# A fused attention, spectral mixer and gated spatial MLP on one core: new orders for all five queues, and the last projection in two fp32 column halves

## The chip, the cores and the metric

The kernel runs on one core of one Trainium2 chip. The metric is device time in microseconds; the time before is the median of three runs. The trace is one profiled execution. TensorE is called PE, VectorE DVE, ScalarE ACT, GpSimd POOL; SP is the queue that issues every DMA of this kernel.

## What is computed

The reference, for batch 4, 4 heads, 1088 positions and model width 128, cut to what matters:

```python
a, b = einsum(S1, x), einsum(S2, x)               # phi(x): 8 x 8 = 64 products, for q and k
out = (phi(q) @ (phi(k).T @ v)) / (phi(q) @ sum(phi(k)) + 1e-6)      # attention without softmax
u  = x + real(fft(fft(x, axis=1), axis=2))        # x: the heads side by side
un = (u - mean(u)) / sqrt(var(u) + 1e-6)
x2 = u + relu(un @ w_ch1) @ w_ch2
h  = relu(x2 @ w_in); u, v = halves of h          # 512 columns each
vn = (v - mean(v)) / sqrt(var(v) + 1e-6)
gated = u * (w_spatial @ vn + b_spatial)          # w_spatial: 1088 x 1088
y  = gated @ w_out                                # 512 x 128
```

## The kernel before, in words

Everything is kept with the features on the partitions and the positions on the free axis, in three chunks of 384, 352 and 352 columns (`CHUNKS`). The four batches are worked through one after the other, each overlapped with the next: the front of batch b+2 (attention, DFT, first MLP) is mixed into the spatial product of batch b. The fronts of batches 0 and 1 come first of all, and while they run W, the spatial matrix, is loaded and split.

Most large products are taken three times over: a value is split into a rounded part (`_hi`, written by ACT as fp32r) and a rest (`_lo`, by POOL or DVE as value minus rounded part), and `three` (line 1873) adds hi times hi, hi times lo and lo times hi. Some products take the fp32 values as they are (`.bitcast(F32)`); the profile shows an fp32 matmul as two instructions.

The order of the work is written out by hand, one list of calls for each engine: SP's at lines 302 to 343, POOL's at 428 to 570, ACT's at 792 to 1207, DVE's at 1402 to 1692, PE's at 2005 to 2629. An engine works through its list strictly in order; each call begins with the semaphore waits that it needs, so whatever stands behind a waiting call in the same list waits with it.

The names and lines that matter here:
- Loads: `load_k` (227), `load_v` (237; from the second batch on it waits until `kv` of the batch before has read the tile), `load_q` (243), `load_center` (272: w_ch1 and the centering matrix), `load_tables` (277), `load_wi` (282: w_in and w_ch2), `load_ds` (287: the DFT table, 1164.5 KB), `load_w(n)` (254). W comes in nine row blocks of 544 KB through two stage buffers: block n may be issued when POOL has made the rest of block n-2.
- The ring of W: `load_w(n)`, then `round_w(n)` on ACT (574), then three calls of `w_rest_of(n, c)` on POOL (366).
- Attention: `ab` (1741) and `keys` (1706) project q and k, `query` (PE 1761, ACT 610) and `features_q` (DVE 1260) make phi(q), `kv` (1728) and `weights_nd` (DVE 1239) the state, `numden` (1776) numerator and denominator; `den_copy` and `num_copy` (ACT 619, 628) take them out of PSUM, `den_invert` and `divide` (DVE 1273, 1280) divide.
- `keys(1, 0)` on PE waits for the load of k, for `num_copied` to reach 2 (both `num_copy(0, 0)` and `num_copy(0, 1)` on ACT done) and for all six `features_q` of batch 0.
- DFT: `fold_even`, `fold_odd` (DVE 1288, 1296), `dft_over_d`, `dft_over_s` (PE 1792, 1808), `dft_copy`, `sines_copy` (ACT 636, 642), `cos_sin`, `residual` (DVE 1304, 1313).
- First MLP: `u_round`, `square`, `hidden` (ACT), `u_rest`, `raw_rest` (POOL), `center_u`, `variance`, `up`, `down` (PE), `h1_rest`, `add_mlp` (DVE). The first `up` waits for both `raw_rest`, that is for w_ch2's rest too.
- Gated part: `v_half`, `spatial`, `gate_u`, `project` (PE 1911, 1931, 1968, 1984), `gate` (DVE 1389), `g_round` (ACT 746), `g_rest` (POOL 395), `out_copy` (ACT 762), `store` (SP 221).

In the list of ACT before, `round_w(0)` stands between `den_copy(0, 1)` and `den_copy(0, 2)`, ahead of `num_copy(0, 1)`. The last projection, j = 47, does not wait for a split: it multiplies the unsplit gate product `gT` by w_out's rounded part and by its rest, both as fp32, over all 352 columns:

```python
if j == B * NC * K2 - 1:
    pe.wait_ge(gate_done, j + 1)
    for w in wo_sb:
        last = mm(out, w[:, d, :].bitcast(F32), gT[:, j % 2, 0:tn], False, w is wo_sb[1])
```

## Time and profile before

| | us |
|---|---|
| median of 3 runs | 456.67 (456.37 to 458.96) |
| the profiled execution, its own time | 457.29 |
| its span in the trace | 455.5 |
| PE busy | 436.9 (96% of the span) |
| DVE, ACT, POOL busy | 217.4, 207.6, 156.5 |
| DMA moved | 17.65 MB, mean 39 GB/s |

The profiled execution took 1.79 us more than its span, and 0.62 us more than the median of the runs. A busy engine is one that executes an instruction; waits for semaphores don't count. Times in the timeline are from the span's start.

### The profile page before, as it was taken

How to read it: one execution, taken by the hardware profiler on the slowest of the kernel's cores; microseconds unless marked ns; L12 is line 12 of the kernel's file. 1: busy time of each engine (PE TensorE's matmuls, PEld its weight loads, DVE VectorE, ACT ScalarE, POOL GpSimd, SP SyncE). 2: the span in 40 equal slices, each digit the busy share in tenths (PEclk: the TensorE clock that was granted, in tenths of full speed). 3: DMA queues.
4: the chain of work that ended last, by engine and by line, in shares of the span. 5: the costliest groups of instructions: out<-in, count | busy, mean ns of one | idle time of the engine just before them, and what ended most of it. 6: DMA issues, size and time to landing. Idle time of an engine off the chain costs nothing.

```text
span 455.5 us, 6697 instructions
## 1 busy us (share of the span) xinstructions
PE 436.9 (96%) x2519; PEld 407.9 (90%) x2519; DVE 217.4 (48%) x483; ACT 207.6 (46%) x457; POOL 156.5 (34%) x160
## 2 busy tenths in 40 slices
PE   7959978799999999999999999999999999999997
PEld 5648857699999999999999899999999999999996
DVE  3563688979533444666524364474621027411100
ACT  3645796765432633754441452665422235423121
POOL 3226653563330022652260110563312414533220
PEclk9979999999999999999999999999999999999999
DMA  8943151010010003000010000000000000000000
GB/s 277 274 169 92 58 168 33 1 49 3 8 45 1 0 1 118 17 1 17 1 52 19 0 1 17 2 0 17 0 1 17 2 17 0 1 16 19 0 17 16
DMA packets 7772, 17.65 MB, mean 39 GB/s; under 512 B 736, under 2 KB 3936, under 8 KB 7650
## 3 DMA queue, kind: packets, MB, share of 16 engines
q1 hardware_dynamic: 7740, 17.23, 11.9%
q8 instruction: 20, 0.33, 0.3%
q14 instruction: 12, 0.09, 0.1%
HBM read 15.00 MB, written 2.23 MB: 38 GB/s over the span
## 4 chain that ended last, share of the span: by engine, by line
PE 90%; ACT 3%; DMA 2%; issue 2%; POOL 1%; DVE 1%; SPq 1%; DVEq 0%; ACTq 0%
PE spatial L1698 52%; PE hidden L1698 20%; PE front L1698 18%; DMA stream<-qT 1%; DMA stage<-wT 1%; POOL w_lo L370 1%; POOL u_lo L379 0%; POOL v_lo L421 0%; ACT w_hi L578 0%; ACT w_ta L582 0%; ACT stream L633 0%; ACT w_tb L581 0%; ACT stream L634 0%; ACT early_next L625 0%; SPq L233 0%
## 5 line engine op out<-in xcount | busy, mean ns | idle before, releaser
L1698 PE MATMUL spatial<-w_hi,v_hi 128*128 128x352 f32 (+1 forms) x384 | 128.9, 336 | 0.1
L1698 PE MATMUL spatial<-w_lo,v_hi 128*128 128x352 f32 (+1 forms) x384 | 125.7, 327 | 0.0
L1698 PE MATMUL spatial<-w_hi,v_lo 128*128 128x352 f32 (+1 forms) x384 | 125.6, 327 | 0.0
L400 POOL TENSOR_TENSOR g_lo<-late,g_hi 128x352 fp32r<-128x352 f32 (+1 forms) x47 | 45.7, 977 | 170.4 <-ACT g_hi L751 170.4
L1399 DVE TENSOR_TENSOR late<-spatial,late 128x352 f32<-128x352 f32 (+1 forms) x48 | 25.6, 534 | 105.3 <-PE spatial L1698 67.4
L1698 PEld LDWEIGHTS spatial<-w_hi,v_hi 128*128 128x128 f32 x384 | 72.1, 188 | 2.5 <-DVE late L1399 0.5
L1698 PEld LDWEIGHTS spatial<-w_lo,v_hi 128*128 128x128 f32 x384 | 72.1, 188 | 1.8
L1698 PEld LDWEIGHTS spatial<-w_hi,v_lo 128*128 128x128 f32 x384 | 72.1, 188 | 0.0
L421 POOL TENSOR_TENSOR v_lo<-vn,v_hi 128x512 fp32r<-128x512 f32 x32 | 41.6, 1304 | 58.5 <-ACT v_hi L739 58.5
L751 ACT ACTIVATE g_hi<-late 128x352 fp32r<-128x352 f32 (+1 forms) x47 | 23.3, 504 | 41.6 <-DVE late L1399 41.6
L760 ACT ACTIVATE late<-hidden 128x352 f32<-128x352 f32 (+1 forms) x40 | 18.6, 465 | 35.0 <-PE hidden L1698 30.7
L1359 DVE SCALAR_TENSOR_TENSOR h_lo<-front,h_hi 128x352 fp32r<-128x352 f32 (+1 forms) x48 | 24.8, 529 | 19.5 <-ACT h_hi L692 19.2
L692 ACT ACTIVATE h_hi<-front 128x352 fp32r<-128x352 f32 (+1 forms) x48 | 22.3, 471 | 22.7 <-PE hidden L1698 12.5
L1378 DVE BATCH_NORM_STATS2 bst<-vn 128x6 f32<-128x512 f32 x36 | 24.6, 684 | 15.0 <-ACT vn L720 14.9
L370 POOL TENSOR_TENSOR w_lo<-stage,w_hi 128x352 fp32r<-128x352 f32 (+1 forms) x24 | 22.3, 956 | 18.1 <-ACT w_hi L578 18.1
L720 ACT ACTIVATE vn<-hidden 128x512 f32<-128x512 f32 x32 | 19.0, 594 | 18.5 <-PE hidden L1698 14.1
L1386 DVE TENSOR_SCALAR vn<-vn,mv,vr 128x512 f32<-128x512 f32 x36 | 25.1, 698 | 1.3
L739 ACT ACTIVATE v_hi<-vn 128x512 fp32r<-128x512 f32 x32 | 20.0, 627 | 4.8 <-DVE vn L1386 4.7
L1698 PE MATMUL hidden<-h_hi,w_hi 128*128 128x352 f32 (+1 forms) x48 | 16.8, 350 | 1.2 <-DVE h_lo L1359 1.2
L1698 PE MATMUL front<-u_hi,w_hi 128*128 128x352 f32 (+1 forms) x48 | 16.5, 343 | 1.3 <-DVE h_lo L1359 1.3
L1698 PE MATMUL front<-ds_sb,early 91*128 91x273 f32 x72 | 17.4, 394 | 0.1
L1698 PEld LDWEIGHTS front<-ds_sb,early 91*128 91x128 f32 x72 | 13.4, 189 | 3.3 <-ACT early L639 0.6
(222 smaller groups left out, 865.3 us busy)
## 6 DMA issues: line engine op xcount, KB each, us to landing
stage<-wT SPq DMA_DIRECT2D x8, 544.0 KB, 3.7
v_sb<-vN SPq DMA_DIRECT2D x4, 576.0 KB, 5.8
stream<-qT SPq DMA_DIRECT2D x3, 544.0 KB, 3.7
out<-o_sb SPq DMA_DIRECT2D x8, 176.0 KB, 1.8
ds_sb<-dft_s SPq DMA_DIRECT2D x1, 1164.5 KB
early<-kT SPq DMA_DIRECT2D x2, 576.0 KB, 3.7
out<-o_sb SPq DMA_DIRECT2D x4, 192.0 KB, 2.1
early_next<-kT SPq DMA_DIRECT2D x1, 576.0 KB, 7.2
```

The costliest lines, as they stand in the source:

```text
L370: pool.tensor_tensor(w_lo[:, n, t0:t0 + tn], stage[n % 2][:, t0:t0 + tn], w_hi[:, n, t0:t0 + tn].bitcast(F32), ALU.subtract).then_inc(w_re ...
L400: pool.tensor_tensor(g_part[1][:, i % 2, 0:tn], gT[:, i % 2, 0:tn], g_part[0][:, i % 2, 0:tn].bitcast(F32), ALU.subtract).then_inc(g_split, 1)
L421: pool.tensor_tensor(v_lo[:, n, :], vn[:, i % 3, :], v_hi[:, n, :].bitcast(F32), ALU.subtract).then_inc(v_ready, 1)
L692: act.activation(h1_part[0][:, k % 2, 0:tn], hidden_bank(k)[:, 0:tn], ACT.Relu).then_inc(h1_rounded, 1)
L720: act.activation(vn[:, i % 3, :], v_bank(n)[:, :], ACT.Relu).then_inc(v_relu, 1)
L739: act.activation(dst, vn[:, i % 3, :], ACT.Copy).then_inc(v_rounded, 1)
L751: act.activation(g_part[0][:, i % 2, 0:tn], gT[:, i % 2, 0:tn], ACT.Copy).then_inc(g_rounded, 1)
L1359: nc.vector.scalar_tensor_tensor(out=h1_part[1][:, k % 2, 0:tn], in0=hidden_bank(k)[:, 0:tn], scalar=0.0, in1=h1_part[0][:, k % 2, 0:tn].b ...
L1378: link(nc.vector.bn_stats(bst[:, i % 2, :], vn[:, i % 3, :]))
L1386: nc.vector.tensor_scalar(vn[:, i % 3, :], vn[:, i % 3, :], mv[:, i % 2, 0:1], vr[:, i % 2, :], ALU.subtract, ALU.mult).then_inc(vn_done, 1)
L1399: nc.vector.tensor_tensor(gT[:, i % 2, 0:tn], s_bank(c, d)[:, 0:tn], u_sb[:, i % 2, 0:tn], ALU.mult).then_inc(gate_done, 1)
L1698: return nc.tensor.matmul(out, lhsT, rhs, start=start, stop=stop)
```

## The change

All five lists are put in another order. Which calls they hold stays the same, but for `load_wo_last` (one new load of 64 KB), `gate_half` and `project_end`, which take the place of the last `gate` and the last `project`. `load_k(0)` is split in its two halves as calls. The core of the diff:

```diff
+        wo_last = sb("wo_last", [P, DM], over="ds_sb")
+        last_cols = ((0, CHUNKS[NC - 1][1] // 2), (CHUNKS[NC - 1][1] // 2, CHUNKS[NC - 1][1]))
...
-            def load_k(b):
+            def load_k(b, half=0):
...
+            def load_wo_last():
+
+                sp.wait_ge(dft_cos, 2 * B)
+                sp.wait_ge(dft_sin, 2 * B)
+                sp.dma_start(wo_last[:], w_out[(K2 - 1) * P:K2 * P, :]).then_inc(ld_last, 16)
...
-                act.wait_ge(g_used, K2 * (i + 1))
+                act.wait_ge(g_used, K2 * (i + 1) + (1 if i == B * NC - 1 else 0))
...
+            def gate_half(half):
+
+                i = B * NC * K2 - 1
+                a, z = last_cols[half]
+                dve.wait_ge(u_relu, i + 1)
+                dve.wait_ge(s_done, i + 1)
+                dve.wait_ge(g_used, i - 1)
+                nc.vector.tensor_tensor(gT[:, i % 2, a:z], s_bank(NC - 1, K2 - 1)[:, a:z], u_sb[:, i % 2, a:z],
+                                        ALU.mult).then_inc(gate_done, 1)
...
+            def project_end(half):
+
+                j = B * NC * K2 - 1
+                a, z = last_cols[half]
+                if half == 0:
+                    pe.wait_ge(ld_last, 16)
+                pe.wait_ge(gate_done, j + 1 + half)
+                mm(XP[1][:, a:z], wo_last[:], gT[:, j % 2, a:z], False, half == 1).then_inc(g_used, 1)
```

The lists, where the prediction speaks of them (before, then after):

```
SP, first loads
  before: wk, k0 (both halves), q0 first part, expand, v0, q0 rest, center, k1, tables,
          wi, q1, ds, w(0), w(1), v1, wo, w(2), ...
  after:  wk, k0 first half, q0 first part, k0 second half, expand, v0, q0 rest, k1, tables,
          q1, center, ds, wi, v1, w(0), w(1), wo, w(2), ...
SP, later
  before: w(7), v2, w(8), b, q2, k2, q3, store(0,0), v3, store(0,1), store(0,2), k3, store(1,0), ...
  after:  w(7), w(8), b, k2, v2, q2, store(0,0), store(0,1), store(0,2), k3, v3, q3, store(1,0),
          store(1,1), store(1,2), wo_last, ...
ACT, from query(0,2,1)
  before: den_copy(0,0), num_copy(0,0), ab_round(1,0), den_copy(0,1), round_w(0), den_copy(0,2),
          num_copy(0,1), query(1,0,0), num_copy(0,2), keys(1,0), keys(1,1), round_w(1), dft_copy(0,0), ...
  after:  den_copy(0,1), num_copy(0,1), ab_round(1,0), den_copy(0,2), query(1,0,0), num_copy(0,2),
          w1_round, raw_round(0), dft_copy(0,0), keys(1,0), dft_copy(0,1), dft_copy(0,2), round_w(0),
          query(1,0,1), keys(1,1), round_w(1), sines_copy(0,0), sines_copy(0,1), ab_round(1,1),
          raw_round(1), query(1,1,0), round_w(2), round_w(3), u_round(0,0), square(0,0), ...
DVE, batch 0 (after)
          den_invert(0,0), features_q(0,2,0), features_q(0,2,1), divide(0,0), den_invert(0,1),
          ab_rest(1,0), divide(0,1), den_invert(0,2), divide(0,2), fold_even(0), fold_odd(0), ...
POOL, first calls
  before: raw_rest(0), w_rest_of(0..2, all), w_rest_of(3,0), w_rest_of(3,1), raw_rest(1), u_rest(0,0), ...
  after:  raw_rest(0), w_rest_of(0..1, all), u_rest(0,0), raw_rest(1), w_rest_of(2, all), ...
PE, from ab(1,0)
  before: ab(1,0), numden(0,2), query(1,0,0), keys(1,0), keys(1,1), center_w1, query(1,0,1),
          dft_over_d(0, 0..2), ...
  after:  ab(1,0), numden(0,2), query(1,0,0), center_w1, keys(1,0), keys(1,1), dft_over_d(0, 0..2),
          query(1,0,1), ...
PE, the end
  before: spatial(3,2,2,8,9), spatial(3,2,3,5,8), project(3,2,1), spatial(3,2,3,8,9),
          project(3,2,2), project(3,2,3)
  after:  spatial(3,2,2,8,9), spatial(3,2,3,5,9), project(3,2,1), project(3,2,2),
          project_end(0), project_end(1)
```

## Rows read from the trace of the kernel before

**Rows 1.** The windows: stretch, its length, busy time (instructions), clock, DMA share, GB/s.
```profile
core 0: us, PE busy (x) PEld busy (x) DVE busy (x) ACT busy (x) POOL busy (x), PEclk, DMA share, GB/s
0.00:23.30 23.30, 19.46 (x96) 14.12 (x96) 11.08 (x22) 11.10 (x24) 6.28 (x14) 1.00 0.92 275
23.30:28.96 5.66, 0.00 (x0) 0.03 (x1) 1.57 (x5) 3.01 (x6) 1.92 (x3) 0.91 0.60 217
28.96:34.70 5.74, 5.74 (x21) 4.71 (x22) 5.63 (x12) 2.80 (x6) 1.10 (x2) 0.50 0.30 97
...
48.50:90.40 41.90, 35.70 (x173) 27.92 (x173) 34.25 (x78) 32.47 (x66) 23.39 (x24) 1.00 0.22 68
...
100.00:440.00 340.00, 339.92 (x2018) 328.45 (x2018) 149.98 (x336) 140.77 (x322) 107.45 (x102) 1.00 0.04 14
```

**Rows 2.** The timeline of PE: start, us, engine line op, shapes, [idle before <- releaser].
```profile
6.67 2.12 PE L1698 MATMUL front<-wk_sb,early 128*128 128x64 f32 x18
...
22.67 0.62 PE L1698 MATMUL spatial<-q_next,expand_r 128*128 128x384 f32 x2
28.96 4.07 PE L1698 MATMUL spatial<-wk_sb,early_next 128*128 128x64 f32 x18 [5.67 <-issue]
...
38.58 5.80 PE L1698 MATMUL front<-ds_sb,early 91*128 91x273 f32 x24
...
90.41 0.34 PE L1698 MATMUL spatial<-w_hi,v_hi 128*128 128x384 f32 x1
```

**Rows 3.** The timeline of ACT, 21 to 29 us.
```profile
21.96 0.46 ACT L626 ACTIVATE early<-spatial 64x352 f32<-64x352 f32 x1
25.85 1.11 ACT L578 ACTIVATE w_hi<-stage 128x1088 fp32r<-128x1088 f32 x1 [3.44 <-DMA stage<-wT]
...
28.41 0.46 ACT L634 ACTIVATE stream<-spatial 64x352 f32<-64x352 f32 x1
```

**Rows 4.** The timeline of DVE, 31 and 41 us.
```profile
31.01 0.72 DVE L1294 TENSOR_TENSOR early<-stream 128x543 f32<-128x543 f32 x1
...
41.65 0.44 DVE L1309 TENSOR_TENSOR early<-front,vn 128x273 f32<-128x273 f32 x1 [1.91 <-PE front L1698]
```

**Rows 5.** The tile stage: count, ns min/median/max, first and last start; last, landing.
```profile
L370 POOL TENSOR_TENSOR w_lo<-stage,w_hi x24: 922/941/1030, 27.0 to 78.5; 128x352 fp32r<-128x352 f32 x16, 128x384 fp32r<-128x384 f32 x8
L578 ACT ACTIVATE w_hi<-stage x8: 1102/1109/1122, 25.9 to 68.2; 128x1088 fp32r<-128x1088 f32 x8
...
DMA to landing us min/median/max: 3.5/3.6/4.0
```

**Rows 6.** The waits of PE, 36 to 100 us: us in total, times, longest.
```profile
PE front L1698 <- DVE h_lo L1359: 1.3, 2, 0.9
PE front L1698 <- POOL u_lo L379: 1.2, 1, 1.2
```

**Rows 7.** The timeline of DVE, 85 us.
```profile
85.05 0.95 DVE L1359 SCALAR_TENSOR_TENSOR h_lo<-front,h_hi 128x352 fp32r<-128x352 f32 x2
```

**Rows 8.** The timeline of SP's DMA issues, 226 us.
```profile
226.97 0.34 SPq L235 DMA_DIRECT2D early<-kT  x1
```

**Rows 9.** The timeline of PE, 231 to 236 us.
```profile
231.96 1.00 PE L1698 MATMUL front<-wk_sb,early 128*128 128x64 f32 x8
...
235.69 0.88 PE L1698 MATMUL spatial<-stream,wk_sb 128*128 128x384 f32 x2
```

**Rows 10.** The timeline of all engines, the last 6 us.
```profile
450.32 0.32 PE L1698 MATMUL spatial<-w_tb,v_tb 128*128 128x352 f32 x1
...
450.73 0.53 DVE L1399 TENSOR_TENSOR late<-spatial,late 128x352 f32<-128x352 f32 x1 [1.70 <-PE spatial L1698]
...
451.31 0.86 PE L1698 MATMUL hidden<-late,wo_hi 128*128 128x352 f32 x2
...
452.01 0.76 PE L1698 MATMUL hidden<-late,wo_lo 128*128 128x352 f32 x2
452.80 0.46 ACT L769 ACTIVATE o_sb<-hidden 128x352 f32<-128x352 f32 x1 [3.24 <-PE hidden L1698]
```

More of the change, by code:

```diff
@@ L337, in _ @@
             store(1, 2)
+            load_wo_last()
             store(2, 0)
@@ L434, in _ @@
             w_rest_of(1, 2)
+            u_rest(0, 0)
+            raw_rest(1)
             w_rest_of(2, 0)
@@ L816, in _ @@
+            raw_round(0)
+            dft_copy(0, 0)
             keys(1, 0)
+            dft_copy(0, 1)
+            dft_copy(0, 2)
+            round_w(0)
+            query(1, 0, 1)
             keys(1, 1)
             round_w(1)
-            dft_copy(0, 0)
-            query(1, 0, 1)
-            dft_copy(0, 1)
-            dft_copy(0, 2)
-            w1_round()
+            sines_copy(0, 0)
+            sines_copy(0, 1)
+            ab_round(1, 1)
+            raw_round(1)
+            query(1, 1, 0)
@@ L839, in _ @@
+            ab_round(1, 2)
             hidden(0, 0, 0)
             hidden(0, 0, 1)
-            ab_round(1, 2)
+            u_round(0, 2)
             den_copy(1, 0)
             num_copy(1, 0)
+            query(1, 2, 0)
             hidden(0, 0, 2)
-            deviation(0, 0)
-            query(1, 2, 0)
-            round_w(5)
             hidden(0, 0, 3)
+            round_w(4)
+            num_copy(1, 1)
             hidden(0, 1, 0)
+            hidden(0, 1, 1)
             query(1, 2, 1)
@@ L851, in _ @@
             den_copy(1, 1)
-            num_copy(1, 1)
-            round_w(6)
-            hidden(0, 1, 1)
-            den_copy(1, 2)
-            x2_round(0, 0)
-            deviation(0, 1)
-            num_copy(1, 2)
-            deviation(0, 2)
-            hidden(0, 1, 2)
-            hidden(0, 1, 3)
-            round_w(7)
-            round_w(8)
+            round_w(5)
+            x2_round(0, 0)
+            den_copy(1, 2)
+            deviation(0, 1)
+            hidden(0, 1, 2)
+            deviation(0, 2)
@@ L2094, in _ @@
-            center_u(1, 2)
-            spatial(0, 0, 3, 0, 2)
+            down(0, 2, 3)
+            spatial(0, 0, 2, 0, 1)
+            spatial(0, 0, 0, 0, 1)
+            spatial(0, 0, 3, 0, 1)
+            center_u(1, 1)
+            spatial(0, 0, 1, 0, 1)
+            center_u(1, 2)
+            variance(1, 0)
+            v_half(0, 4)
+            spatial(0, 0, 1, 1, 2)
+            spatial(0, 0, 0, 1, 2)
+            variance(1, 1)
+            spatial(0, 0, 3, 1, 2)
             spatial(0, 0, 2, 1, 2)
-            variance(1, 1)
@@ L2189, in _ @@
+            spatial(0, 1, 2, 1, 3)
+            query(2, 1, 0)
+            spatial(0, 1, 2, 3, 5)
+            spatial(0, 1, 1, 6, 7)
+            spatial(0, 1, 2, 5, 6)
             gate_u(0, 1, 2)
             query(2, 1, 1)
-            spatial(0, 1, 2, 3, 4)
+            spatial(0, 1, 1, 7, 9)
             gate_u(0, 1, 3)
             ab(2, 2)
-            spatial(0, 1, 2, 4, 9)
+            spatial(0, 1, 2, 6, 7)
+            spatial(0, 1, 3, 0, 1)
+            numden(2, 1)
             query(2, 2, 0)
-            numden(2, 1)
+            project(0, 1, 0)
@@ L2322, in _ @@
             ab(3, 0)
+            gate_u(1, 1, 0)
+            spatial(1, 1, 1, 1, 2)
             spatial(1, 1, 0, 1, 2)
             project(1, 0, 2)
+            query(3, 0, 0)
+            spatial(1, 1, 0, 2, 6)
+            keys(3, 1)
+            query(3, 0, 1)
+            spatial(1, 1, 0, 6, 8)
             project(1, 0, 3)
-            query(3, 0, 0)
-            spatial(1, 1, 0, 2, 5)
-            query(3, 0, 1)
+            kv(3, 0)
+            spatial(1, 1, 0, 8, 9)
+            ab(3, 1)
@@ L2357, in _ @@
-            project(1, 1, 1)
-            spatial(1, 1, 2, 8, 9)
-            numden(3, 2)
-            spatial(1, 1, 3, 5, 6)
-            spatial(1, 2, 0, 0, 4)
-            spatial(1, 1, 3, 6, 9)
+            spatial(1, 1, 2, 0, 5)
+            ab(3, 2)
+            spatial(1, 1, 3, 2, 3)
+            gate_u(1, 1, 3)
+            numden(3, 1)
+            query(3, 2, 0)
+            spatial(1, 1, 3, 3, 5)
+            spatial(1, 1, 2, 5, 6)
+            query(3, 2, 1)
+            project(1, 1, 0)
@@ L2369, in _ @@
             dft_over_d(3, 2)
-            project(1, 1, 3)
-            gate_u(1, 2, 1)
+            spatial(1, 2, 1, 0, 1)
+            spatial(1, 2, 0, 4, 5)
             dft_over_s(3, 0, 1)
@@ L2448, in _ @@
-            spatial(2, 0, 3, 5, 6)
+            up(3, 2, 1)
+            spatial(2, 0, 0, 5, 6)
+            spatial(2, 0, 3, 4, 5)
+            gate_u(2, 0, 0)
+            spatial(2, 0, 0, 6, 7)
+            spatial(2, 0, 1, 3, 4)
+            down(3, 2, 0)
+            up(3, 2, 2)
+            down(3, 2, 1)
+            spatial(2, 0, 1, 4, 5)
+            spatial(2, 0, 2, 5, 6)
+            up(3, 2, 3)
+            spatial(2, 0, 3, 5, 6)
+            spatial(2, 0, 1, 5, 6)
+            down(3, 2, 2)
@@ L2626, in _ @@
             project(3, 2, 1)
-            spatial(3, 2, 3, 8, 9)
             project(3, 2, 2)
-            project(3, 2, 3)
+            project_end(0)
+            project_end(1)
 def dft_tables():
```

1232 lines of the change are left out of this document (599 added, 633 removed).

## The prediction

> **What bounds the kernel now.** First the windows [rows 1]: from 100 to 440 us PE is busy for 339.92 of 340.00 us, so there the kernel is as long as PE's work, and neither an order nor a load can gain. What there is to gain lies before and behind it. PE stood still for 5.66 us from 23.30 to 28.96, and in the next 5.74 us it worked throughout, but at a granted clock of 0.50. From 48.50 to 90.40 it stood still for 41.90 - 35.70 = 6.2 us. DVE and ACT, with 34.25 and 32.47 us, are busy there for about 80% of the time: no engine but PE is full, and the idle time comes from the order in which they serve PE.
>
> Then the timelines, for the cause of the first stop. PE's row at 28.96 says "issue" after 5.67 us [rows 2], so the releaser must be found by the code. `keys(1, 0)` waits for `num_copied` to reach 2. ACT ends the copy at 21.96 at 22.42, stands still for 3.44 us until the first block of W lands, rounds it (1.11 us), and only then takes the copies behind it; the one that ends `num_copy(0, 1)` starts at 28.41 and ends at 28.87 [rows 3], 0.09 us before PE goes on. The wait is that of `round_w(0)` for its load, in front of copies that need no W. The half clock follows the stop.
>
> **Part 1: the first stop goes.** In the new list of ACT `num_copy(0, 1)` stands ahead of `round_w(0)`. I went through the new lists by hand, each call starting at the later of the end of the call before it and of what it waits for. DMA is busy for 0.92 of the first 23.30 us [rows 1], so loads land by the bytes ahead of them: w(0) before was the last of 6060 KB and its rounding began at 25.85 [rows 3]; after, 6636 KB end with it, as v1 (576 KB) goes ahead: 2.1 + 23.75 x 6636/6060 = 28.1 us (2.1 us: about when the bytes start to flow, my estimate). k1 and q1 come earlier in the bytes than before, center later, but still within 3.6 MB, by about 15 us. The first q features are some 0.8 us earlier than before, but `den_invert(0, 0)` on DVE then stands ahead of two `features_q`, so `ab(1, 0)` comes about 0.7 us later than before, and `query(1, 0, 0)` at 23.0 us instead of 22.67 [rows 2]. From there PE has `center_w1` (0.9), the 18 key matmuls (2.1 us as in the first batch at 6.67 [rows 2], where they took 4.07 in the second at half the clock), then `dft_over_d(0, 0)` at 26.3, when DVE has ended `fold_even`: it began at 31.01 before [rows 4], and now at 25.5, behind `divide(0, 2)`. The three `dft_over_d` end at 29.0. `round_w(0)` comes at 29.7 in ACT's list, after w(0) has landed, with 1.6 us to spare.
> Before, the same work was done just ahead of 38.58, where `dft_over_s` starts [rows 2]: 37.9, less 0.35 for one `query` that now stands behind it. The gain is 37.55 - 29.0 = 8.5 us. Checked from the other side: the stop of 5.67 plus half of the 5.74 us at clock 0.50 (2.87) is 8.54.
> The clock's part hangs on the stop being gone. In the 6.2 us of scattered idle time from 48.50 to 90.40 it stayed at 1.00 [rows 1]; the waits that I find after are below 2 us each. The Trainium skill (TensorE: Matmul & The Clock Gate, section "Why this matters for your kernels") says that idle gaps between bursts of matmuls drop the clock to half. By that rule the sum would be the same here, and it would turn against the change only in the rival below in which a new stop as long as the old one appears; the trace agrees, with 0.50 behind a stop of 5.67 us.
>
> **Part 2: from the first DFT to the first spatial product.** Before, this ran from 37.9 to 90.41 [rows 2], with 6.2 us of waits in it, the largest of them for `h1_rest` on DVE and `u_rest` on POOL [rows 6]. The change puts `raw_rest(1)` and `u_rest(0, 0)` ahead of `w_rest(2)`, `w_rest(7, 1..2)` behind `v_rest`, the tail `round_w(7)` and `round_w(8)` behind `dft_copy(1, ..)`. But it doesn't shorten what DVE, ACT and POOL do, and PE now arrives 8.5 us earlier. What is late next is the ring of W: a load lands in 3.6 us (median), a rounding takes 1.11, three rests 3 x 0.94 = 2.8 [rows 5], 7.5 us for two blocks in flight, 3.8 a block. With `w_rest(0)` from 30.8 and `w_rest(1)` to 36.4, w(3) is issued at 36.4 and lands at 40.0 to 40.4; `round_w(3)` stands in front of `u_round(0, 0)` and `square(0, 0)`, which so end at 42.4, as PE comes to `variance(0, 0)` at 42.1: a wait of about 0.5. `raw_rest(1)` ends at 44.3, so the first `up` waits till then (before it ran at 51.7). w(4), behind `w_rest(2)` (44.3 to 47.1), lands at 51 and holds ACT for 0.8 us. Then PE waits about 0.8, 0.9 and 1.1 us for `hidden(0, 1, 0)`, for the copies in front of `numden(1, 2)` and for `deviation(0, 1)`, each behind a rounding of W; 1.9 for `h1_rest(0, 2, 2)`, which stands behind the residual of batch 1 as before (it began at 85.05 [rows 7], and by my walk at 76.0); and 1.1 for `v_rest(0, 0)`. This is 7 us of waits, against 6.2. My walk itself ends 9.8 us ahead of before, but its durations are mostly rounded down: 45.6 us of PE's work and 7 of waits would be 52.6 where it has 50.7. The truth lies between a loss of 0.8 and a gain of 1.3; I take a gain of 0.3. As ends: nothing of the waits goes and each block of W holds PE for half a microsecond more (-3.5); or the waits go but for 1.7 us (+4.5).
>
> **Part 3: 100 to 440 us.** The lists are permuted, the work of PE is the same, and DVE, ACT and POOL are busy for 44%, 41% and 32% [rows 1]: 0. One edit could cost here: k2, v2, q2 are now issued together after `add_mlp(1, 2)`, and k3, v3, q3 after `add_mlp(2, 2)`; before, q was loaded long before. k3 was issued at 226.97 [rows 8], and PE used k at 231.96 and q at 235.69 [rows 9], 5.0 and 8.7 us later. Three loads are 1.74 MB; at the 275 GB/s of [rows 1] 6.3 us, with the 3.6 us of a single one [rows 5] as floor, so q3 lands 5.5 to 8 us after the issue. In the new list of PE `ab(3, 0)` comes some 6.7 us after that issue, so the cost is 0 to 1.3 us for each; I take 0.1 in all. `load_wo_last` is 64 KB in a quiet queue, long before its use: 0.
>
> **Part 4: the end.** The last `spatial` is issued at 450.32; DVE's gate runs from 450.73 for 0.53; the two fp32 products start at 451.31 and 452.01, and ACT's copy at 452.80 [rows 10]. One product over 352 columns occupies 0.70 us (451.31 to 452.01). After, there is one product's work in two halves: 2 x 0.32 = 0.64 instead of 1.4 us; I allow 0.06 for the second weight load. And as the whole of `spatial(3, 2, 3, 5, 9)` comes ahead of `project(3, 2, 1)`, the gate is ready as soon as `project(3, 2, 1)` has been read; PE goes straight from `project(3, 2, 2)`, ending at about 451.21, into the first half: 0.1 us earlier. A half gate: 128x273 took 0.44 [rows 4] and 128x352 0.53, that is 0.33 for 176 columns by the slope, 0.66 for both; the second is ready at about 451.45, and PE needs it at 451.56. Gain 0.7 + 0.1 - 0.06 = 0.75; bounds 0.5 (each half with a full fixed cost) and 0.9.
> The Trainium skill (VectorE: DVE Perf Modes, section "The TRN2 errata") has a fixed cost per instruction, 120 cycles at 0.96 GHz from PSUM, and advises against small tiles. By its formula, an estimate, a half would take 0.31 us and the two 0.62, against 0.49 for the whole; the cut would cost DVE 0.13 us, and the sum above stays as it is, as PE is the later one by 0.1.
>
> **The sum.** 8.5 + 0.3 - 0.1 + 0.75 = 9.45 us off the profiled execution's 457.29 (span 455.5): 447.8, span 446.1. The median of the runs is 0.62 below that execution: 447.2. I forecast 447.2 us.
>
> **The rivals.**
> *More of the waits goes* (0.20). The new order is served without the 7 us that I find, down to 2 or 3: for it speaks that ACT and DVE have 20% of slack there, against it that the ring of W can't be moved by an order. Part 2 is then +4: 443.5.
> *The ring of W binds* (0.15). `round_w(3)` and `round_w(4)` stand in front of u, squares and hidden; if each load lands 1.5 us later than I have it, PE waits 3.5 us more: 451.0.
> *k3, v3, q3 come late* (0.08). The loads together, with 6 us in between: 1 to 3 us, 449.5.
> *The stop isn't `round_w(0)`'s* (0.03). The label was "issue", so the releaser is inferred; if `keys(1, 0)` stood for its load or a bank, only the end and a little more is gained: 454 to 456.
> *Slower than before* (0.02). One mechanism: `load_v(1)` waits for `kv(0, 1)` and now stands in front of w(0) and w(1), and `round_w(3)` stands in front of all of the first MLP. If w(3) lands after 52 us instead of 40.2, 9.5 us of gain are gone, and a stop that long brings half the clock again (2.9 us at 0.50 as in [rows 1]): with w(3) at 53, 460. It decides where `kv(0, 1)` ends: at 14 to 15 us, while DMA still has bytes queued until about 23, it costs nothing; it would have to end after 33.
>
> **Chances and range.** The forecast 0.52. The range is 442.5 to 451.5: the case of more gain and most of the ring's are in it. About 1% is what a measurement of this kernel can tell from no change. Faster by over 1% (below 452.1): 0.95; within 1%: 0.03; slower by over 1%: 0.02.
>
> **What would show it.** Right: no stop of PE above 2 us behind the first loads, clock 1.00 from 20 to 90 us, the first `dft_over_d` at about 26 us; ACT's first rounding of W at about 30, without a wait for its DMA; the first spatial product between 79 and 84; then PE full to the end; `ab(3, 0)` without a wait; one fp32 product's time behind the last gate and ACT's last copy 0.75 us nearer to the last spatial product. Wrong: a stop of PE that ACT's rounding of a block of W ends, a window at 0.50, or a wait for q or k beyond 100 us.

## The result, and the profile after

The changed kernel runs in 451.17 us (median of 4 runs, 449.28 to 453.86) beside 457.25 for the kernel before on the same chip: a ratio of 0.9879 (95% interval 0.9839 to 0.9918). Run again, beside 17 runs of the kernel before, it took 450.20 (6 runs, 448.79 to 451.57) beside 457.22, a ratio of 0.9847 (0.9812 to 0.9882). The profiled execution took 451.33 us, with a span of 449.5, against 457.29 and 455.5: 5.96 us less. I forecast 9.45 us less, 447.2. The time is inside the range, near its upper end; the direction was right and the size was not.

The windows of the profile after; the first three stretches are those of [rows 1], the others are cut where the clock changes, to 0.2 us:

```profile
core 0: us, PE busy (x) PEld busy (x) DVE busy (x) ACT busy (x) POOL busy (x), PEclk, DMA share, GB/s
0.00:23.30 23.30, 19.55 (x94) 15.24 (x94) 11.27 (x23) 11.02 (x25) 3.92 (x13) 1.00 0.92 277
23.30:28.96 5.66, 5.26 (x37) 4.25 (x36) 4.80 (x13) 4.03 (x8) 1.26 (x1) 1.00 0.56 209
28.96:34.70 5.74, 5.41 (x31) 4.11 (x29) 3.32 (x4) 4.63 (x9) 3.94 (x4) 1.00 0.00 0
48.50:78.70 30.20, 26.23 (x137) 22.03 (x136) 26.00 (x63) 24.01 (x46) 17.13 (x19) 1.00 0.31 93
78.70:85.50 6.80, 6.23 (x21) 5.81 (x21) 5.17 (x9) 3.55 (x9) 5.03 (x5) 0.51 0.00 1
85.50:100.00 14.50, 14.50 (x81) 13.78 (x80) 11.20 (x23) 11.76 (x24) 8.93 (x9) 1.00 0.01 2
100.00:440.00 340.00, 339.44 (x2015) 327.95 (x2014) 145.81 (x326) 137.54 (x318) 105.50 (x101) 1.00 0.05 17
```

Where [rows 1] had 5.66 us without a matmul and then 5.74 us at clock 0.50, PE is now busy for 5.26 and 5.41 us at 1.00. But from 78.5 to 85.3 us, a stretch that ran at 1.00 before, the clock is at 0.50 (the window row, which begins and ends 0.2 us later, reads 0.51). The timeline of PE shows both ends of it, beside the rows that answer to [rows 2]:

```profile
21.62 0.88 PE L1719 MATMUL spatial<-stream,wk_sb 128*128 128x384 f32 x2 [1.99 <-DVE early L1280]
...
23.88 0.62 PE L1719 MATMUL spatial<-q_next,expand_r 128*128 128x384 f32 x2 [0.19 <-DVE q_next L1267]
24.34 1.02 PE L1719 MATMUL hidden<-vn,cen_r 128*128 128x512 f32 x2
25.19 2.12 PE L1719 MATMUL spatial<-wk_sb,early_next 128*128 128x64 f32 x18
27.52 1.55 PE L1719 MATMUL front<-cd_sb,early 128*91 128x128 f32 x12 [0.21 <-DVE early L1304]
...
31.12 3.03 PE L1719 MATMUL front<-ds_sb,early 91*128 91x273 f32 x12 [0.33 <-ACT early L649]
...
77.06 0.43 PE L1719 MATMUL hidden<-h_hi,w_hi 128*128 128x352 f32 x1 [1.87 <-DVE h_lo L1369]
...
80.68 0.66 PE L1719 MATMUL spatial<-w_hi,v_hi 128*128 128x384 f32 x1 [0.57 <-POOL v_lo L431]
81.14 0.52 PE L1719 MATMUL spatial<-w_lo,v_hi 128*128 128x384 f32 x1
```

The key products of batch 1 take 2.12 us instead of 4.07, `dft_over_s` starts at 31.12 instead of 38.58, and the first spatial product at 80.68 instead of 90.41. A spatial product over 384 columns then takes 0.52 us instead of 0.34 [rows 2]. The waits of PE from 20 to 100 us, in total, times and longest, as in [rows 6]:

```profile
PE spatial L1719 <- DVE early L1280: 2.0, 1, 2.0
PE hidden L1719 <- DVE h_lo L1369: 1.9, 1, 1.9
PE hidden L1719 <- ACT early L684: 1.2, 1, 1.2
PE spatial L1719 <- DVE early_next L1280: 0.6, 1, 0.6
PE spatial L1719 <- POOL v_lo L431: 0.6, 1, 0.6
```

The first two are `ab(1, 0)` at 21.62 and `down(0, 2, 2)` at 77.06. Between the last `dft_over_d` and the first spatial product PE stands still for 4.86 us:

```profile
30.20:80.68 50.48, 45.62 (x235) 37.23 (x234) 38.90 (x90) 37.57 (x72) 30.32 (x33) 0.98 0.26 78
```

The end, from the timeline of all engines, which answers to [rows 10]:

```profile
444.54 0.32 PE L1719 MATMUL spatial<-w_tb,v_tb 128*128 128x352 f32 x1
444.70 0.32 PE L1719 MATMUL hidden<-g_hi,wo_hi 128*128 128x352 f32 x1
...
445.48 0.59 DVE L1406 TENSOR_TENSOR late<-spatial,late 128x176 f32<-128x176 f32 x2 [1.74 <-PE hidden L1719]
...
445.97 0.83 PE L1719 MATMUL hidden<-late,wo_last 128*128 128x176 f32 x4
446.84 0.46 ACT L779 ACTIVATE o_sb<-hidden 128x352 f32<-128x352 f32 x1 [2.57 <-PE hidden L1719]
```

From the start of the last spatial product to ACT's copy it is 2.30 us instead of 2.48, though one more projection (three products, 0.48 us) now lies between them: 0.66 us saved.

### The profile page after: what moved, and what is told of

Read it like the earlier page. It is cut to its first block, busy times and chain, and to the rows that moved or that the text cites. A ratio compares the mean times of both kernels' runs of the same rounds, so it can differ in the third digit from the quotient of the medians.

```text
span 449.5 us, 6702 instructions
## 1 busy us (share of the span) xinstructions
PE 437.2 (97%) x2519; PEld 410.6 (91%) x2519; DVE 217.8 (48%) x484; ACT 206.8 (46%) x457; POOL 157.0 (35%) x160
## 4 chain that ended last, share of the span: by engine, by line
PE 85%; DVE 4%; DMA 4%; ACT 3%; POOL 2%; issue 1%; SPq 1%; ACTq 0%; DVEq 0%
PE spatial L1719 50%; PE hidden L1719 19%; PE front L1719 17%; DMA v_sb<-vN 2%; DMA stream<-qT 1%; ACT w_hi L588 1%; DMA stage<-wT 1%; POOL u_lo L389 1%; POOL w_lo L380 1%; DVE stream L1381 0%; DVE stream L1335 0%; DVE stream L1331 0%; POOL v_lo L431 0%; DVE w_tb L1361 0%; DVE h_lo L1369 0%
## 5 line engine op out<-in xcount | busy, mean ns | idle before, releaser
L1419 DVE TENSOR_TENSOR late<-spatial,late 128x352 f32<-128x352 f32 (+1 forms) x47 | 25.1, 533 | 109.4 <-PE spatial L1719 76.8
L389 POOL TENSOR_TENSOR u_lo<-stream,u_hi 128x352 fp32r<-128x352 f32 (+1 forms) x12 | 11.6, 970 | 34.0 <-ACT u_hi L692 34.0
L627 ACT ACTIVATE vn<-spatial 128x352 f32<-128x352 f32 (+1 forms) x21 | 9.9, 470 | 16.4 <-PE spatial L1719 16.3
```

Of the source, the lines that this page charges most:

```text
L1419: nc.vector.tensor_tensor(gT[:, i % 2, 0:tn], s_bank(c, d)[:, 0:tn], u_sb[:, i % 2, 0:tn], ALU.mult).then_inc(gate_done, 1)
```

## The experiments

Each run has its time and the mean granted clock over its span. The kernel before was run beside them, 102 times in all on five chips: median 456.8 us (medians by chip 456.4 to 457.2), mean clock 0.9928. Its 13 runs with a mean clock of 1.00 took 453.64 to 454.64.

### Is the time of the changed kernel fixed, and what of it is the clock's?

`a_again` is the changed kernel once more.

> The changed kernel once more, as the yardstick for the other runs of this chip. Both theories: about 451 us, ratio 0.985 to 0.990 to the kernel before. By the theory that the clock took back the missing 3 to 4 us, the profile shows a stretch of 6 to 7 us at a granted clock of 0.50 that begins at about 79 us, behind the stop of 1.9 us in front of down(0, 2, 2), and runs with less of it are shorter by half of what is missing. By the rival (the missing time is lost somewhere in 100 to 440 us, to late loads or a late ring of W) the place of the half clock differs from run to run and the time doesn't follow it.

Measured: 450.20 us. Its profile has a span of 447.0 and a mean clock of 0.996, against 449.5 and 0.992 in the first: the half clock between 78.5 and 85.3 isn't there, and a shorter one stands between 21.67 and 25.08 us, behind the wait of 2.0 us ahead of `ab(1, 0)`, where the first profile has 1.00:

```profile
21.67:25.08 3.41, 3.41 (x7) 1.91 (x6) 2.32 (x6) 2.05 (x6) 0.00 (x0) 0.50 0.94 360
```

All six runs have 0.992 to 0.996, none 1.00. The stretch at 79 us that my theory expected in each execution did not come in this one; the place changes, as the rival had it, but both places lie behind a wait. So the same wait is followed by a half clock in one execution and not in the next.

`a_fill` keeps the wait ahead of `down(0, 2, 2)` and gives PE work in it:

```diff
+            def fill(n):
+
+                for _ in range(n):
+                    mm(SP[3][:, 0:2 * P], w_nd_main[:, 0, :], w_nd_main.rearrange("p a f -> p (a f)"), True, True)
...
             down(0, 2, 1)
+            fill(4)
             down(0, 2, 2)
```

> Four fp32 matmuls of 256 columns (0.43 us each, 1.7 us in all) into an unused PSUM bank, in the stop of 2.0 us in front of down(0, 2, 2); their result is not used. They end before PE may go on, so they cost nothing themselves. Clock theory (the clock falls at 78.7 us because PE had stood still from 75.0 to 77.06): no window at 0.50 between 70 and 95 us, 3.4 us less than the changed kernel, about 447.5. Rival (another cause of the fall, or the missing time lies elsewhere): the window at 0.50 stays and the time is that of the changed kernel, or up to 0.3 longer.

Measured: 449.64 us (448.58 to 450.16), clock 0.996 to 1.000, with no window at 0.50 in the front of its profile; the 447.5 that I expected did not come. The fill takes the wait up and a little more:

```profile
74.28 1.89 PE L1719 MATMUL spatial<-w_nd 128*128 128x256 f32 x8
76.31 0.43 PE L1719 MATMUL hidden<-h_hi,w_hi 128*128 128x352 f32 x1
```

Work that computes nothing did not cost anything here. Over all variants of the changed kernel with this fill (four, 24 runs) the lowest mean clock is 0.995; over those without it (the changed kernel, `a_early_q`, `a_feat`, `a_numden`, `a_three`; 34 runs) 9 runs are below 0.994. Seven of the nine are the changed kernel's and `a_early_q`'s; the others fell low twice in 18 runs without any fill. The gain in time is small against the spread: median 449.8 against 450.25.

`a_order` tries to shorten that wait by an order: on ACT `hidden(0, 2, 2)` ahead of `v_relu_of(0, 1)` and `(0, 2)`, on DVE `h1_rest(0, 2, 2)` ahead of `residual(1, 1)`.

> The stop in front of down(0, 2, 2) shortened without extra work: hidden(0, 2, 2) ahead of two v_relu in ACT's list, h1_rest(0, 2, 2) between the two halves of the residual in DVE's. PE should go on at about 75.6 instead of 77.06; u of batch 1 comes 0.5 us later, so up to 0.5 of it comes back in front of center_u(1, 0). Clock theory: with a stop of 0.6 instead of 1.9 us the clock stays at 1.00 and the time is 3.4 + 0.5 to 1 us below the changed kernel, about 447. Rival: 0.5 to 1 us below it, with the half clock still there.

Measured: 451.58 us (450.64 to 453.4). The wait in front of `down(0, 2, 2)` shrank to 0.3 us, a new one of 1.7 us for `u_rest` ends at 78.93, and the clock is at 0.50 from 79.1 to 85.9 us all the same. The order moved the wait and saved nothing.

### Was the first stop round_w(0)'s?

`a_round_back` is the changed kernel with this one call put back:

```diff
             den_copy(0, 1)
+            round_w(0)
             num_copy(0, 1)
...
             dft_copy(0, 2)
-            round_w(0)
             query(1, 0, 1)
```

> The changed kernel with round_w(0) put back between den_copy(0, 1) and num_copy(0, 1), all else as in the change. w(0) lands at about 28 us there, so keys(1, 0) would wait until about 31 us, a stop of some 7 us instead of 5.67. My theory (the wait for the rounding in front of the copies is what cost before): the stop comes back as 'issue' and the whole gain of part 1 goes: 457 to 460, slower than the changed kernel by 6 to 9 us. Rival (the stop was for the load of k or for a bank): no new stop, within 1 us of the changed kernel, 450 to 451.

Measured: 458.50 us (457.05 to 462.15, 12 runs), ratio 1.005 (1.0022 to 1.0079) to the kernel before. ACT's row and PE's:

```profile
26.45 1.11 ACT L588 ACTIVATE w_hi<-stage 128x1088 fp32r<-128x1088 f32 x1 [5.17 <-DMA stage<-wT]
```

```profile
29.59 1.01 PE L1719 MATMUL spatial<-q_next,expand_r 128*128 128x384 f32 x2 [4.75 <-DVE q_next L1267]
...
32.10 3.94 PE L1719 MATMUL spatial<-wk_sb,early_next 128*128 128x64 f32 x18
```

One call costs 8.0 us against the 10 runs of the changed kernel (median 450.5): 4.75 us of stop, and the half clock behind it, which shows in the 3.94 us of the keys (mean clock of the 12 runs 0.987). The stop is a wait for the rounding. It has another label and place than before, as `query(1, 0, 0)` now waits for copies behind it too. The load that it waits for landed at 26.45 at the latest, where I had 28.1 for the same bytes.

`b_one_move` does the same to the kernel before: `round_w(0)` behind `keys(1, 1)`, nothing else.

> The kernel before with one call moved: round_w(0) behind keys(1, 1) in ACT's list, so that num_copy(0, 1) no longer stands behind it. If the stop at 23.3 us is round_w(0)'s, it shrinks to below 1 us and the half clock at 29 us goes: 5 to 8.5 us less than before, 449 to 452, less whatever a new fall of the clock takes back (up to 3.4). If the stop is the load of k or a bank, nothing changes: 456 to 458.

Measured: 454.54 us (451.87 to 457.34, 12 runs), ratio 0.9942 (0.991 to 0.9975). The stop shrank to 1.25 us, but a new wait of 1.9 us for ACT's copy of the sines ended at 38.5 us, and a half clock stands behind it from 40.1 to 43.5. I had expected 449 to 452. The one move gives less than half of the change's 6 us: the rest of the new order is what makes room for it.

### Is the half clock the stop's?

`b_fill` is the kernel before with eleven such matmuls (bank SP[1]) between `query(1, 0, 0)` and `keys(1, 0)`.

> The kernel before with eleven fp32 matmuls of 256 columns into a free bank between query(1, 0, 0) and keys(1, 0), so that TensorE works through the stop of 5.67 us while everything it waits for stays. They are 11 x 0.45 = 5.0 us by the four of them in a_fill (1.9 us), so the stop shrinks to about 0.7 us and no instruction behind it moves, but for the clock. Theory A (the half clock of 5.74 us in the profile of before is the stop's): the stretch at 0.50 behind it goes, the second batch's key products take 2.1 us instead of 4.07, and the median comes out 2.9 us lower, 454.3. Theory B (half-clock stretches come at some place of the front in most executions, whatever stands idle just ahead of them, and the stop only adds to their number): the mean clock stays at 0.992 to 0.996 and the median moves by less than 1.5 us, 456 to 457.5. If neither the stop nor the clock counts, 457.2.

Measured: 455.52 us (453.12 to 456.54, 12 runs), between the two. Its rows:

```profile
25.67 4.91 PE L1698 MATMUL spatial<-w_nd 128*128 128x256 f32 x22
30.42 2.12 PE L1698 MATMUL spatial<-wk_sb,early_next 128*128 128x64 f32 x18
```

The keys behind the filled stop run at full speed, and 8 of 12 runs have a mean clock of 0.999 or more, where the kernel before has 13 of 102. So the half clock behind the stop came from PE's standing still. But in this same profile the clock was at 0.50 from 7.5 to 14.3 us, behind the wait of 1.65 us for the first q, where the one of before had 1.00 after a wait of 1.42. PE so came to the fill at 25.67 instead of 23.3 and paid for it, where in the kernel before it would only have had a shorter stop.

### Is the stop of 5.67 us a fixed amount?

Six matmuls (FP[1], operands wk_sb and q; 2.75 us) ahead of `numden(0, 0)`, in the kernel before (`b_slow`) and in the changed one (`a_slow`).

> The kernel before with six fp32 matmuls of 256 columns (6 x 0.45 = 2.7 us of TensorE's time) ahead of numden(0, 0), at about 16 us. What it tests: the load of w(0) lands at 25 to 26.5 us whatever TensorE does, so in the kernel before whatever TensorE loses ahead of that (a slow start, a half-clock stretch) is taken off the stop. If so, the first dft_over_s doesn't move, the stop shrinks from 5.67 to 3 us or less, and the median stays at 457 (456 to 457.7). Rival (the prediction's sum, in which the stop has a fixed length and is ended by the chain of the work): the time rises by 2.7 us, to 459.8.

> The same six matmuls at the same place of the changed kernel, where no stop stands behind them: the 2.7 us should come out nearly whole, 452.5 to 453.5 beside 450.2 to 451.2. If it costs under 1 us, the changed kernel still has a buffer there (a load or DVE's chain behind it), and the difference of the two kernels in the first 38 us isn't a matter of what the stop absorbed.

Measured: `b_slow` 459.48 us (454.39 to 460.91, 12 runs) beside 456.61, `a_slow` 453.86 (452.32 to 457.22). The changed kernel pays 3.4 us, a little more than was put in. The kernel before pays 2.9, which is the rival's number. Its profile says why:

```profile
5.78 1.62 PE L1698 MATMUL hidden<-stream,wk_sb 128*128 128x384 f32 x2 [0.89 <-DMA stream<-qT]
7.19 3.94 PE L1698 MATMUL front<-wk_sb,early 128*128 128x64 f32 x18
...
28.78 0.62 PE L1698 MATMUL spatial<-q_next,expand_r 128*128 128x384 f32 x2
31.67 2.68 PE L1698 MATMUL spatial<-wk_sb,early_next 128*128 128x64 f32 x18 [2.27 <-issue]
```

The first `ab` and the first keys take 1.62 and 3.94 us, where [rows 2] has 0.88 and 2.12, though the granted clock of the windows reads 1.00: PE was slow until about 16 us. By the time that it had done its work the load of w(0) had landed, and the stop was down to 2.27 us, which is the way of the copies through ACT (`round_w(0)` and `den_copy(0, 2)` ahead of `num_copy(0, 1)`). Of five profiles of the old first loads three have this slow start. One of them is that of `b_new_end` (below), which has no added matmuls, and its stop is as short:

```profile
29.66 3.92 PE L1731 MATMUL spatial<-wk_sb,early_next 128*128 128x64 f32 x18 [2.28 <-issue]
```

So there were two kernels before in one: with a fast start the stop is long, with a slow one short, and not below this way of the copies. `b_warm` (`warm(6)` in place of `warm(4)`, so that PE doesn't stand still ahead of the first `ab`) and `b_slow_warm` (both edits) test it.

> The kernel before with warm(6) instead of warm(4): two more fp32 matmuls of 256 columns at the start, which fill the 1.4 us in which TensorE waits for q ahead of the first ab. Theory (that idle time lets a slow start last until 15 us in many executions, and the stop at 23 us takes most of it up): the first ab lasts 0.88 us in the profile, the stop is the long one of 5 us or more, and the median moves by less than 1.5 us, 455.5 to 457. Rival (the slow start is not absorbed but paid): 453.5 to 454.5, 2.5 us or more faster.

> b_slow (six fp32 matmuls, 2.7 us, ahead of numden(0, 0)) with warm(6). Theory: without the slow start TensorE reaches numden(0, 2) at 23.8 us, still 2 us before the first rounding of W ends, so the six matmuls are taken up by the stop: 455.5 to 457, the same as b_warm within 0.7 us. Rival (the stop absorbs nothing, what stands on TensorE is paid): b_warm plus 2.7 us.

Measured: `b_warm` 456.56 us (455.7 to 457.67, 12 runs), `b_slow_warm` 456.35 (454.42 to 457.27, 12 runs), beside 456.38. Six matmuls more cost nothing. The two timelines of PE, first `b_warm`:

```profile
20.86 1.42 PE L1698 MATMUL front<-early,w_nd 128*128 128x352 f32 x4 [0.49 <-ACT stream L634]
22.43 0.62 PE L1698 MATMUL spatial<-q_next,expand_r 128*128 128x384 f32 x2
26.55 4.07 PE L1698 MATMUL spatial<-wk_sb,early_next 128*128 128x64 f32 x18 [3.50 <-issue]
```

and `b_slow_warm`:

```profile
23.19 1.42 PE L1698 MATMUL front<-early,w_nd 128*128 128x352 f32 x4 [0.49 <-ACT stream L634]
24.76 0.61 PE L1698 MATMUL spatial<-q_next,expand_r 128*128 128x384 f32 x2
27.64 4.07 PE L1698 MATMUL spatial<-wk_sb,early_next 128*128 128x64 f32 x18 [2.27 <-issue]
```

The stop of `b_warm` is 3.50 us and not the 5 or more that I expected: ACT's rounding of w(0) could begin at 23.44, when the load landed, and not at 25.85 as in [rows 3]. The landing of the same load moves by 2.4 us between executions, and the stop's length with it. PE comes 2.3 us later to `numden(0, 2)` and 1.1 us later to the keys in `b_slow_warm`: the stop takes 1.2 us. The clock gives back the rest: its half-clock stretch is 10.2 us long in the profile of `b_warm` (25.31 to 35.55) and 6.8 in that of `b_slow_warm` (27.54 to 34.37), and the mean over the 12 runs is 0.9902 in `b_warm` (0.988 to 0.992 in each) and 0.9937 in `b_slow_warm`, that is 4.5 and 2.9 us lost of 455. What PE lost early, the kernel before got back at the stop. With `warm(6)` no run has a mean clock above 0.992: without the slow start the half clock is there each time, and by the one profile a stop of over 3 us ahead of it.

### Where is the missing microsecond of part 1?

`dft_over_d` started at 27.52, not 26.3, and `ab(1, 0)` waits 2.0 us. Three orders were tried against it. `a_feat`: DVE's `features_q(0, 2, 0)` and `(0, 2, 1)` ahead of `den_invert(0, 0)`. `a_numden`: PE's `numden(0, 1)` behind `query(0, 2, 1)`. `a_three`: both, and on ACT `query(0, 2, 0)` and `(0, 2, 1)` ahead of `den_copy(0, 0)`; so each stands as in the kernel before. `a_all` is `a_feat` with the fill and the loads of `a_early_q` (below), `a_numden_fill` and `a_three_fill` have the fill.

> The changed kernel with features_q(0, 2, 0) and features_q(0, 2, 1) ahead of den_invert(0, 0) on VectorE. The wait of 2.0 us of ab(1, 0) shrinks by the length of den_invert (some 1.0 to 1.2 us), and divide(0, 0) comes no later as it waits for the copies; fold_even is not later either. Theory (that wait is the 1 us that part 1 came out short): 449.0 to 449.8. Rival (the next thing is late then: num_copy(0, 1) on ScalarE or the fold on VectorE): no gain, 450.2, with a new wait in front of numden(0, 2) or dft_over_d(0, 0).

> The changed kernel with numden(0, 1) back behind query(0, 2, 1), as it stood before. Theory: its 1.3 us of work cover the copies and features that ab(1, 0) waits for; that wait falls from 2.0 to 0.7 us or less, and everything behind it comes 1.0 to 1.3 us earlier: 449.2 to 449.8 (450.2 to 451.2 without). Rival (the chain through den_copy(0, 1), the divisions and the folds is late then): a wait of 1 us comes back at dft_over_d(0, 0) and the time stays, 450.2 to 451.

> The changed kernel with query(0, 2, 0) and (0, 2, 1) ahead of den_copy(0, 0) on ScalarE, the two features_q(0, 2, .) ahead of den_invert(0, 0) on VectorE, and numden(0, 1) behind query(0, 2, 1) on TensorE: all as they stood in the kernel before. Theory: the wait of ab(1, 0) goes (under 0.3 us) and ab(1, 0) starts 1.5 us earlier in the profile; numden(0, 2) then waits 0.5 us for num_copy(0, 0), as before, so 1.0 us is gained: 448.6 to 449.2 (450.7 for the changed kernel over 16 runs, 449.5 for a_numden). Rival (the divisions and folds of batch 0 are late in its place): a wait of 1 us or more at query(1, 0, 0) or dft_over_d(0, 0), 449.5 to 450.5.

Measured: 450.13 us (449.25 to 450.71), 449.53 (449.01 to 454.49), 451.05 (448.91 to 452.25). The wait ahead of `ab(1, 0)` is 1.8 us in `a_feat` and 2.1 in `a_numden`: both theories fell, though the time of `a_numden` lies in its theory's range. In `a_three` it is gone, and this is what PE does instead:

```profile
19.41 0.88 PE L1719 MATMUL spatial<-stream,wk_sb 128*128 128x384 f32 x2
21.18 1.42 PE L1719 MATMUL front<-early,w_nd 128*128 128x352 f32 x4 [0.89 <-ACT stream L644]
24.25 0.61 PE L1719 MATMUL spatial<-q_next,expand_r 128*128 128x384 f32 x2 [1.65 <-DVE q_next L1267]
24.70 1.02 PE L1719 MATMUL hidden<-vn,cen_r 128*128 128x512 f32 x2
25.56 2.12 PE L1719 MATMUL spatial<-wk_sb,early_next 128*128 128x64 f32 x18
27.55 1.55 PE L1719 MATMUL front<-cd_sb,early 128*91 128x128 f32 x12
```

Two new waits of 0.89 and 1.65 us, and the first DFT at 27.55, where the changed kernel has 27.52. DVE's `fold_even(0)` starts at 26.77 in `a_three` and at 26.75 in the changed kernel (26.00 to 26.86 over the five profiles that have its order there), at 27.19 in `a_feat` and 27.38 in `a_numden`: no order of the three brings it forward. It isn't fixed in time, as it starts at 29.07 in `a_slow`, later by about the 2.75 us that PE was given ahead of `numden(0, 0)`. So the chain that begins there, of copies on ACT and of inversions, divisions and folds on DVE, is what bounds this place, and not the wait of `ab(1, 0)`.

> The changed kernel with a_feat's order, a_fill's four matmuls in the stop ahead of down(0, 2, 2) and a_early_q's order of the later loads. If the stop of 1.9 us ahead of down(0, 2, 2) is what most often precedes a half-clock stretch, the mean clock is 0.996 to 1.000 in all runs, as in a_fill, and the median is that of a_fill less a_feat's gain: 448.5 (448 to 449.3). Rival (half-clock stretches come by themselves, a_fill was luck): clock as in the changed kernel, 0.992 to 0.996, and 449.5 to 450.5.

> a_numden with a_fill's four matmuls in the stop ahead of down(0, 2, 2). If both work: 448.4 to 449.0, the fastest of the study, with a clock of 0.996 to 1.000 in all runs. If the fill only ever had luck: as a_numden.

> a_three with a_fill's four matmuls ahead of down(0, 2, 2). a_fill, a_all and a_numden_fill had no run with a mean clock under 0.995 in 18; if that is the fill's doing, here too, and 448.2 to 448.9. If it does nothing: as a_three.

Measured: 450.15 us (449.25 to 452.72), 449.33 (448.84 to 450.53), 450.99 (448.72 to 452.14). None beats the changed kernel by more than the spread of its runs; `a_numden_fill` is the fastest in the median, ratio 0.9858 (0.9829 to 0.9887) to the kernel before. The profile of `a_three_fill` has a slow start of its own: PE comes to the first DFT at 29.98, 2.4 us later than in `a_three`, and its span is 450.4 at a mean clock of 1.00. In the new order nothing takes that up.

### The loads and the end

`a_early_q` is the changed kernel with the later loads in the order of before, `b_new_end` the kernel before with the new end alone. Its edit leaves the last spatial product in two pieces, unlike what its expectation says.

> The changed kernel with the later loads in the order of before (q2 ahead of k2 and v2, q3 ahead of store(0, 0), v3 behind it, k3 ahead of store(1, 0)). By the profile of the changed kernel ab(3, 0) waits only 0.2 us for q and nothing for k, so the time should not move: within 0.3 us of the changed kernel, 449.9 to 450.5. Rival (loads bunched at 121 and 223 us hold up more than the waits name): 0.5 to 1 us faster, with PE busy for all of 100 to 440 us.

> The kernel before with nothing of the change but its end: wo_last loaded, the last gate and the last projection in two column halves, and the last spatial product's one piece. The prediction's part 4 gives 0.75 us (0.5 to 0.9): 456.4 beside 457.2. In the profile the time from the start of the last s_done row (3,2,2) to ACT's last copy should fall from 4.3 to 3.6 us. Rival (the halves cost DVE and PE their fixed parts again, or the gate is what binds): 0.2 us or less.

Measured: `a_early_q` 451.16 us (448.83 to 453.97), no gain: the late loads of k, v and q cost nothing that can be seen. `b_new_end` 457.10 us (453.34 to 459.26) beside 457.08; the interval of the ratio is 0.9969 to 1.0035, too wide for 0.7 us, so the times show no gain and only the profile can:

```profile
451.74 0.32 PE L1731 MATMUL spatial<-w_tb,v_tb 128*128 128x352 f32 x1
...
452.16 0.59 DVE L1418 TENSOR_TENSOR late<-spatial,late 128x176 f32<-128x176 f32 x2 [1.70 <-PE spatial L1731]
...
452.64 0.83 PE L1731 MATMUL hidden<-late,wo_last 128*128 128x176 f32 x4
453.51 0.46 ACT L778 ACTIVATE o_sb<-hidden 128x352 f32<-128x352 f32 x1 [2.53 <-PE hidden L1731]
```

From the last spatial product to ACT's copy 1.77 us instead of 2.48: the halves save 0.71 us. The changed kernel, with the spatial product in one piece as well, saves 0.66, so that this part of the change shows no gain.

## Why the prediction was right in its direction and wrong in its size

**Part 1, the stop itself: right, its end 1.2 us off.** `round_w(0)` in front of the copies was the cause (`a_round_back`), and with it behind them no wait above 2 us is left. But `dft_over_d(0, 0)` started at 27.52 and not at 26.3, since `fold_even(0)` started at 26.75 and not at 25.5. I timed the chain from the copies and `den_invert` to the fold too short, by 0.5 to 1.4 us over the five profiles of this order; `a_three` shows that this chain and not the wait of `ab(1, 0)` sets the start. At `dft_over_s` the changed kernel is 7.46 us ahead (38.58 less 31.12). Some of that shortfall is this execution's own: its first keys and the first `ab` ran slow, and the second profile of the same kernel comes to `ab(1, 0)` 1.2 us earlier, at 20.39.

**Part 1, the clock: the step that failed.** "The clock's part hangs on the stop being gone. In the 6.2 us of scattered idle time from 48.50 to 90.40 it stayed at 1.00 [rows 1]; the waits that I find after are below 2 us each." From that I booked 2.87 us as a gain like any other. The half clock behind the stop did come from the stop (`b_fill`). But one execution's windows don't say where the clock will not fall: in the changed kernel it fell behind the wait of 1.87 us, at 78.5 us, in the first profile, behind that of 1.98 us, at 21.7 us, in the second, and nowhere in the front in that of `a_fill`. The sum has no term for this. "A window at 0.50" was my own sign of being wrong, and it came. Time lost is the missing clock times the span: (1 - 0.9928) x 455.5 = 3.3 us in the kernel before (102 runs), (1 - 0.9940) x 449.5 = 2.7 us in the changed one (10 runs). The clock gave 0.6 us, not 2.87. By medians, 456.8 less 450.5 (10 runs), 6.3 us were gained of 9.45; 2.3 of the missing 3.1 are this term. In the pair of profiles 5.80 us of PE's work ran at half clock before (27.94 to 34.76) and 6.26 after (78.50 to 85.33), so the clock gave nothing there. PE's busy time says the same: 436.9 us before and 437.2 after, while its idle time fell from 18.6 to 12.3. All that was gained is idle time.

Term by term, in this pair: part 1 gave 7.1 us (37.55 less 30.4, where the last `dft_over_d` ends; the 2.9 us of the old half clock are in it) for 8.5, part 2 gave 1.4 for 0.3, part 3 cost 0.5 for 0.1, part 4 gave 0.7 for 0.75, and the new half clock cost 3.1 (half of 6.26) for nothing. That is 5.6 of the 6.0 us between the spans; 0.4 stays unassigned.

The Trainium skill (TensorE: Matmul & The Clock Gate, section "Why this matters for your kernels") has idle gaps between bursts of matmuls as what drops the clock. I kept that rule for a stop as long as the old one. The gaps that the section names are longer than the waits left here; the traces have the fall behind waits of 1.65 to 2.1 us too, 11 times in 25, and the measurement decides.

**The stop's length: booked as fixed, and it isn't.** 5.67 us is what a fast start leaves when the load lands at 25.85, and 3.50 when it lands at 23.44 (`b_warm`). After a slow start it is 2.28 (`b_new_end`). Delays ahead of the stop come out at nearly the same time as none (`b_warm`, `b_slow_warm`) until that floor is reached. The check "5.67 plus 2.87 is 8.54" held for the profiled execution alone; that this execution lay near the median was luck.

**Part 2: fewer waits than found by the walk.** I took a gain of 0.3 us from the first DFT to the first spatial product, with 7 us of waits against 6.2. PE waited 4.86 us there (the window from 30.20 to 80.68), and 6.3 before, so 1.4 us were gained. The first spatial product started at 80.68, inside the predicted 79 to 84, with 0.8 us of half clock already in it. Its start alone isn't a measure of the gain, as the new list of PE puts `v_half(0, 4)` and `center_u(1, 1)` behind it. The wait for `h1_rest(0, 2, 2)` was to be 1.9 us and is 1.9; that for `v_rest(0, 0)` 1.1, and is 0.6 (1.2 in `a_three_fill` and `a_feat`). The ring of W cost less than I feared: `round_w(0)` came at 30.97 without a wait, predicted 29.7, and no wait of PE names a block of W.

**Part 3: 0.1 us predicted; 0.5 us in the windows.** PE is busy for 339.44 of 340 us against 339.92. 0.2 of it is `ab(3, 0)` waiting for q, which I had said would not wait, and 0.3 a wait for `h1_rest` on DVE; moving those loads back gained nothing measurable.

**Part 4: 0.75 predicted, 0.66 measured**, 0.71 for the halves alone. Inside the bounds of 0.5 to 0.9; the 0.1 us for the undivided spatial product did not come. The two half gates took 0.59 us, 0.66 by my slope.

**The rivals.** More waits gone: in part, 4.9 us are left where I found 7 and this rival had 2 to 3; its 4 us of gain became 1.4. The ring of W binding: no, though its 451.0 is the time measured, by another cause. k3, v3, q3 late: no. The stop another's: no. Slower: no.

## What to carry to other kernels

A stop and the half clock behind it are two terms. The first goes with its cause; the second is a share that is spread over executions, so price it from the mean clock of many runs before and keep most of it as loss while waits of 1.7 us and more are left. Where an engine waits for a load that lands when it lands, whatever the engine does, ask what the engine loses in front of that for nothing: the stop is a buffer, and a kernel without it pays such losses in full (2.75 us of added matmuls cost 3.4 in `a_slow` and nothing in `b_slow_warm`). When an order takes one wait away, look for the chain that ends last at the next meeting point, and walk that one, not the wait.
